# A Fourier filter and two mixture-of-experts layers: GpSimd waits for the landing of every four scatters

## The edit

GpSimd issues its scatters in groups of four and waits on the semaphore that the DMAs raise before it issues the next one. In the filter that is a wait behind every fourth of 24 scatters; in the first mixture it is one more wait, behind the fourth of eight. `passed` is a counter that nobody waits for.

```diff
@@ filter_stage, gpsimd: def scatter(t, lo=0, hi=G) @@
                 for g in range(lo, hi):
                     pool.indirect_dma_start(
                         out=region[0], out_offset=bass.IndirectOffsetOnAxis(ap=idx[:, g:g + 1], axis=0),
                         in_=rows[:, g], in_offset=None, bounds_check=REGION - 1, oob_is_err=False,
                     ).then_inc(scattered[g // 4], 16)
+                    if g % 4 == 3:
+
+                        batch = B - 1 if isinstance(t, int) else t
+                        pool.wait_ge(scattered[g // 4], 16 * 4 * (batch + 1))
+                        pool.sem_inc(passed, 1)
@@ mixture_stage, gpsimd: def scatter(s, par) @@
+                per = 16 * NB * (1 + first)
                 for n in range(NB):
                     if first:
                         pool.indirect_dma_start(
...
                     ).then_inc(scattered, 16)
-                per = 16 * NB * (1 + first)
+                    if first and n == 1:
+
+                        pool.wait_ge(scattered, per * s + 16 * 4)
+                        pool.sem_inc(passed, 1)
                 pool.wait_ge(scattered, per * s + per)
                 pool.sem_inc(rows_free, 1)
```

## The program it belongs to

```python
X = np.fft.rfft(x, axis=1)
y = np.fft.irfft(X * (filt_r + 1j * filt_i)[None], n=2496, axis=1)   # [8, 2496, 256]

# first mixture, 19968 tokens
e = argmax(x @ w_gate); gate = softmax(x @ w_gate)[e]
out = gate * (relu(x @ w1[e]) @ w2[e])          # w1 [8, 256, 1024], w2 [8, 1024, 256]

# second mixture
do_compute = x @ w_skip > 0
out = x
out[do_compute] = x + gate * (relu(x @ w1[e]) @ w2[e])
```

## The kernel as it stood

| what | us |
|---|---|
| time, median of 3 executions (lowest, highest) | 2591.71 (2584.57, 2608.84) |
| span of the profiled execution, which is its own time | 2915.7 |
| PE, PEld busy | 2258.9, 1962.7 |
| DVE, ACT, POOL busy | 1102.7, 728.1, 739.0 |
| filter (profile, to the last scatter) | 0 to 829.6 |
| 192 scatters of the filter, mean of one | 1.002 |
| 168 + 252 scatters of the mixtures, mean of one | 0.983, 0.992 |

### Profiler output for the unedited kernel

How to read it: one execution, slowest core, us unless ns; L and a number is a source line. 1 busy time by engine, 2 the same in 40 slices (tenths; PEclk the granted TensorE clock), 3 DMA queues, 4 the chain that set the end, 5 groups by cost and what they waited for, 6 DMA issues and landing times. The chain is left out here.

```text
span 2915.7 us, 45414 instructions
## 1 busy us (share of the span) xinstructions
PE 2258.9 (77%) x13445; PEld 1962.7 (67%) x13446; DVE 1102.7 (38%) x2764; ACT 728.1 (25%) x1272; POOL 739.0 (25%) x643
## 2 busy tenths in 40 slices
PE   6977887788738888886888868888687267699675
PEld 4755665567537778775778767777677266688665
DVE  1423431344234444343444434444343333344332
ACT  1221222212122232322323223232222122232221
POOL 0033203320323232422323213232222122224211
PEclk7987988888569899997999979989898588899887
DMA  9764666555321201012010110201102122222211
GB/s 251 209 170 133 162 173 175 144 148 168 82 77 31 72 29 65 31 33 75 23 65 28 38 59 27 78 29 36 32 26 73 50 68 70 75 72 79 67 35 39
DMA packets 171009, 240.24 MB, mean 82 GB/s; under 512 B 21100, under 2 KB 141633, under 8 KB 170480
## 3 DMA queue, kind: packets, MB, share of 16 engines
q1 hardware_dynamic: 119471, 166.73, 19.8%
q0 software_dynamic: 29760, 50.81, 5.6%
q10 hardware_dynamic: 21632, 20.45, 2.5%
HBM read 137.75 MB, written 126.64 MB: 91 GB/s over the span
## 5 line engine op out<-in xcount | busy, mean ns | idle before, releaser
L1292 PE MATMUL mix_p_o<-mix_w_hi,mix_h_hi 128*128 128x256 f32 x1855 | 535.8, 289 | 5.8 <-DVE mix_rows L1215 4.0
L1292 PE MATMUL mix_p_o<-mix_w_lo,mix_h_hi 128*128 128x256 f32 x1832 | 516.9, 282 | 0.0
L1292 PE MATMUL mix_p_o<-mix_w_hi,mix_h_lo 128*128 128x256 f32 x1832 | 515.6, 281 | 0.0
L1041 POOL DMA_INDIRECT region<-mix_rows,mix_next_idx x168 | 165.1, 983 | 949.8 <-DVE mix_rows L1213 885.0
L1268 PE MATMUL mix_p_h<-mix_x_hi,mix_w_hi 128*128 128x512 f32 (+2 forms) x504 | 216.9, 430 | 198.2 <-issue 176.6
L1292 PEld LDWEIGHTS mix_p_o<-mix_w_hi,mix_h_hi 128*128 128x128 f32 x1855 | 349.6, 189 | 10.7 <-DVE mix_rows L1215 5.2
L442 POOL DMA_INDIRECT region<-rows,idx x192 | 192.4, 1002 | 630.9 <-issue 630.6
L1292 PEld LDWEIGHTS mix_p_o<-mix_w_hi,mix_h_lo 128*128 128x128 f32 x1832 | 345.6, 189 | 2.3
L1292 PEld LDWEIGHTS mix_p_o<-mix_w_lo,mix_h_hi 128*128 128x128 f32 x1832 | 345.0, 188 | 0.0
L1045 POOL DMA_INDIRECT out<-mix_rows,mix_out_idx x252 | 250.0, 992 | 347.9 <-DVE mix_rows L1215 272.1
L1188 DVE SCALAR_TENSOR_TENSOR mix_h_lo<-mix_p_h,mix_h_hi 128x512 fp32r<-128x512 f32 x252 | 172.9, 690 | 312.6 <-ACT mix_h_hi L1096 305.8
(11 more groups left out here) (177 smaller groups left out, 3572.7 us busy)
## 6 DMA issues: line engine op xcount, KB each, us to landing
mix_xin<-region SPq DMA_DIRECT2D x65, 520.0 KB
stage<-w SPq DMA_DIRECT2D x32, 1024.0 KB, 7.4
stage<-x_t SPq DMA_DIRECT2D x48, 416.0 KB
a_dram<-a_out SPq DMA_DIRECT2D x48, 416.0 KB
c_dram<-c_out ACTq DMA_DIRECT2D x104, 192.0 KB
rows<-c_dram SPq DMA_DIRECT2D x48, 416.0 KB
b_in<-a_dram SPq DMA_DIRECT2D x16, 768.0 KB, 9.3
region<-zero_rows SPq DMA_DIRECT2D x16, 520.0 KB, 3.1
```

The lines of the kernel that those rows point to most:

```text
L1041: pool.indirect_dma_start(out=region[1], out_offset=bass.IndirectOffsetOnAxis(ap=next_idx[:, par, n:n + 1], axis=0), in_=rows[:, par, n], ...
L1292: mm = nc.tensor.matmul(p_o[n % 2][:, 0:D], h[:, f, tok], w[:, par, at], start=(f == 0 and i == 0), stop=(f == chunks - 1 and i == len(pro ...
```

## Expected

The prediction asked where GpSimd ends last: 0 us for the filter's loop, 12 us at the filter's end and 5 us in the first mixture, 17 us in sum. 2591.7 + 17 = 2609 us, between 2565 and 2650 us.

## On the chip

Run time went up by 5.2%.

The kernel with the change takes 2730.61 us (median of 4 executions, 2723.08 to 2736.02), the kernel before 2600.28 us beside it. The ratio is 1.0517, with a 95% interval of 1.0458 to 1.0577: 5.2% slower, some 130 us. The forecast was 2609 us, between 2565 and 2650.

A forecast was written before the change was run, and what follows sets the result against it.

The forecast's parts named there:

- The price of a wait: On GpSimd behind a scatter: 2.70 us to the next instruction instead of 0.30 us, so about 2.4 us per wait.
- The filter's loop hides the waits: Filter's loop: last scatters land near 675 us, stage d's load is issued at 679.2 us; 4 us to spare, 0 us counted.
- the held loads: Filter's loop: landings of 5 us instead of 2.4 would hold stage d back, 10 us a batch; slower by over 1%: 0.3.
- The filter's end: Last batch of the filter: nothing hides its five waits of 2.4 us, which add 12 us.
- The first mixture: 42 tiles get one wait each, free except two cases where the weights' split stands behind a late scatter: 5 us.
- The way to a faster kernel: Filter: pauses let ScalarE's stores through, 8 us saved in each of 7 batches, 2553 us; faster by over 1%: 0.2.

## Looking back

### Why the prediction was wrong

**The main cause.** The waits make GpSimd's scatters of one batch take 45 us instead of 30, and the loads that reuse their buffers go out as the groups land, the last of them 48 to 50 us behind the first scatter and not 36. TensorE now waits for loads in the middle of stage d, for 1.3 to 3.5 us at the longest in each of six batches, and its granted clock falls from 1.00 to 0.50 for 34 to 45 us of the batch. A batch of the filter takes 93 us instead of 75. With the waits in the filter alone the kernel took 2708.77 us against 2587.41 us, 121 us of the 130. With the same waits and filler products in stage d the loads stayed as late, the clock came to 0.88 to 0.94 and 45 us came back, although the filler alone costs 23 us in the kernel without waits. So a good part of the loss, some 45 us, is the clock. The rest is the pace of the loads and the filter's longer end.

An estimate from the rows of one batch says how the two go together. At half clock TensorE takes 7.6 us for the products behind one load, and the loads come one per 7.5 us. So up to the last load a faster clock would only have made it wait longer, and this batch loses the 11 us by which the last load is late (47.6 us and not 36.4). Behind the last load nothing is held any more, and there half clock costs some 7 us: 11.0 us to the next batch's first products instead of 5.8, and 1.7 us in the first of these. Together that is the 18 us of a batch. So the two overlap, and half clock by itself can cost more than these 7 us: in a loop without any added wait, with its loads in time, two batches of six fell to half clock and took 87 and 89 us instead of some 75.

**The price of a wait: right, a little small.** It was taken as 2.4 us, from the idle time behind a tile's last scatter. In the profile after, the idle time at a pause is mostly 2.6 us where it was 0.3 us, and up to 4.6 us while stage a's stores and stage d's loads are on the way; five pauses add 15 us to a batch's scatters, not 12. "DMA: Bandwidth & Descriptors" of the Trainium skill, in "Anatomy of one DMA — SWDGE (gpsimd) path", gives 2.0 us and the bytes at 436 GB/s for one such DMA, which for 104 rows of 1040 bytes is an estimate of 2.2 us; the shortest pauses here, 2.56 us, lie a little above it, the longest, 4.62 us, at twice that.

**"The filter's loop hides the waits": wrong, and this is the step that failed.** The prediction counted 0 us for the loop, since the last group would land near 675 us and the load that needs it was issued at 679.2 us: 4 us to spare. That load was late for another reason. The profiled execution of before took 2915.7 us where timed ones took 2600, and in it ScalarE stood still for 6 to 8 us at a time while the scatters ran, so the first load of stage d came 35.4 us behind the first scatter. In the profile of the kernel with the wait in the first mixture alone, which has the same filter and a span of 2594.0 us, it comes 14.0 us behind, the last three by 28, 32 and 36 us, and in stage a TensorE waits 0.31 us for ScalarE where it waited 17 us. There the 45 us of paced scatters are longer than anything that could hide them. The slack was a property of the disturbed execution and not of the kernel. The prediction did name the held loads as a way to a slower kernel, at 10 us a batch and only if the landings took 5 us. The pauses took 2.6 to 4.6 us, and a batch lost 18 us.

**The clock: missing from the sum.** No term was made for what a gap in TensorE's work does behind the gap. In the profile after, 28.9 us of busy time of one batch lie in a stretch at half the clock. Work that takes 72 us in a batch at a clock of 0.98 takes 89 us at 0.78: 72 times 0.98 and 89 times 0.78 are both about 70 us. "TensorE: Matmul & The Clock Gate" of the Trainium skill describes this in "HAM oscillation — how this bites in real kernels": a wait for a DMA between stretches of products lets the gate throttle, and what follows runs at half rate. The trace agrees on the fall. On the way back it differs: the section "What's actually happening" has the clock return once work is sustained, whereas here TensorE was busy from 655 to 684 us at 0.50, through the rest of stage d, and came back to 1.00 only when the next batch's first products had begun; the measurement decides.

**The filter's end: right.** 12 us were forecast. With the waits in the last batch alone its scatters took 41.6 us instead of 30.0, and the kernel 17 us more, with an interval of 4 to 30.

**The first mixture: right mechanism, too small.** 5 us were forecast, from two late splits of the weights. With the mixture's wait alone the kernel took 20 us more (10 to 31). All six splits that follow a tile's scatters were late, not two, and each made its tile some 2 us longer (33.4 us against 31.6 us in the mean). That is 11 of the 20 us; the rest was not traced.

**The way to a faster kernel: it did not come.** The thought was that pauses would let ScalarE's stores through. In undisturbed executions of the filter without the waits there is little standstill to relieve: TensorE waits 0.31 us for ScalarE in stage a and 1.2 to 3.1 us ahead of stage d.

What stays open is how the 76 us that remain with the filler split between the held loads, the half clock that is left and the filler's own cost; the 11 and 7 us above are an estimate from one batch, and no run holds the loads back with TensorE at full clock throughout. The loads of `b_in`, queued behind the last held load, go out 10 us later than without the waits, but in the profile after TensorE waits for them in no batch of the loop.

### What to carry to other kernels

A wait for the landing of a group just issued costs the whole trip each time, on an engine that may be idle; what counts is who waits for the buffers it frees, and what stands behind that one in its queue. Waiting for the group before costs a sixth of it (21 us against 121 us). Before slack is read from a profile, hold its span against the timed executions: slack seen in an execution that ran 12% long may not exist. And a gap of one to a few us in TensorE's work is to be priced with the stretch behind it.

### What was not expected of the hardware

After a gap of 3.48 us TensorE's clock fell to 0.50 and stayed there through 29 us in which it was busy nearly all the time. The length of the gap doesn't tell what follows: in filters without the added waits a gap of 2.47 us was followed by one window of 5 us with a clock of 0.66 and then by 1.00, while in another batch one of 1.05 us went before some 30 us at 0.50. In both long stretches the clock stayed at 0.50 through what was left of stage d and came back in the first products of the next batch; with filler products in stage d it came back within 10 us, in these. Work that nobody needs, placed in stage d, made the kernel with the waits 45 us faster.
